# A fused attention and expert kernel: the squares of one frame on VectorE, and a new order of the attention's calls

**Profiler page.** The page is one execution under the profiler, slowest core; times in us unless marked ns, Lnnn a source line. Parts: engine busy times, 40 slices in busy tenths (PEclk is TensorE's granted clock), DMA queues, the critical chain, the costliest instruction groups (busy, mean ns, idle before and its releaser), DMA issues.

```text
span 519.5 us, 9890 instructions
## 1 busy us (share of the span) xinstructions
PE 453.2 (87%) x3712; PEld 409.6 (79%) x3712; DVE 347.5 (67%) x551; ACT 270.2 (52%) x425; POOL 43.2 (8%) x50
## 2 busy tenths in 40 slices
PE   0539999999930499999999989999999999999995
PEld 0327788899920499999999988999989999899994
DVE  2589898863260377767777776877747787478750
ACT  5999998573450366666666653343333333343312
POOL 3000000000047800000000000000030000200002
PEclk9969999999965599999999999999999999999999
DMA  8980000100023786576666672332333333220001
GB/s 320 423 351 2 5 3 3 3 3 3 3 71 137 258 276 190 188 220 198 203 196 186 197 220 87 94 119 91 92 121 107 106 96 109 92 70 1 0 1 63
DMA packets 27149, 63.75 MB, mean 123 GB/s; under 512 B 7894, under 2 KB 9430, under 8 KB 27100
## 3 DMA queue, kind: packets, MB, share of 16 engines
q1 hardware_dynamic: 25564, 58.34, 35.0%
q0 software_dynamic: 1536, 4.74, 2.4%
HBM read 58.28 MB, written 4.76 MB: 121 GB/s over the span
## 4 chain that ended last, share of the span: by engine, by line
PE 82%; DVE 5%; POOL 3%; DMA 3%; issue 3%; ACT 2%; SPq 0%; POOLq 0%; DVEq 0%; ACTq 0%
PE banks L1285 17%; PE banks L1283 17%; PE banks L1284 16%; PE banks L1293 8%; PE banks L1067 4%; PE banks L1294 4%; PE banks L1022 3%; POOL rows_by_slot L389 3%; PE banks L1090 2%; PE banks L1053 2%; PE banks L1093 2%; PE banks L1056 2%; PE banks L1103 1%; DMA th<-a_im_rows 1%; PE banks L1277 1%
## 5 line engine op out<-in xcount | busy, mean ns | idle before, releaser
L942 DVE TENSOR_TENSOR w_lo<-raw_early,w_hi 128x768 fp32r<-128x768 f32 x84 | 80.0, 957 | 30.4 <-ACT w_hi L597 29.4
L642 ACT ACTIVATE g_hi<-g_all 128x512 fp32r<-128x512 f32 x48 | 30.4, 634 | 118.7 <-DVE g_all L995 116.3
L597 ACT ACTIVATE w_hi<-raw_early 128x768 fp32r<-128x768 f32 x84 | 70.5, 844 | 31.9 <-PE banks L1294 31.7
L1283 PE MATMUL banks<-w_hi,g_hi 128*128 128x384 f32 x192 | 65.1, 339 | 0.5 <-DVE g_lo L997 0.5
L1285 PE MATMUL banks<-w_hi,g_lo 128*128 128x384 f32 x192 | 65.0, 339 | 0.0
L1284 PE MATMUL banks<-w_lo,g_hi 128*128 128x384 f32 x192 | 64.9, 338 | 0.0
L1293 PE MATMUL banks<-h_hi_lo,w_hi 128*128 128x448 f32 x192 | 63.9, 378 | 0.4 <-DVE h_hi_lo L958 0.4
L997 DVE TENSOR_TENSOR g_lo<-g_all,g_hi 128x512 fp32r<-128x512 f32 x48 | 33.3, 693 | 44.3 <-ACT g_hi L642 44.3
L1283 PE MATMUL banks<-ys_hi,w_hi 128*128 128x512 f32 x144 | 56.1, 389 | 1.4 <-DVE ys_lo L972 1.4
L1285 PE MATMUL banks<-ys_hi,w_lo 128*128 128x512 f32 x144 | 57.1, 397 | 0.0
L1284 PE MATMUL banks<-ys_lo,w_hi 128*128 128x512 f32 x144 | 56.8, 395 | 0.0
(11 more groups left out here) (146 smaller groups left out, 934.0 us busy)
## 6 DMA issues: line engine op xcount, KB each, us to landing
raw_early<-weights SPq DMA_DIRECT2D x84, 384.0 KB, 3.6
raw_late<-weights SPq DMA_DIRECT2D x28, 384.0 KB, 3.0
xq<-q_rows SPq DMA_DIRECT2D x3, 776.0 KB, 16.7
xq<-rows_by_slot SPq DMA_DIRECT2D x12, 194.0 KB, 4.2
kk<-k_rows SPq DMA_DIRECT2D x3, 768.0 KB, 18.1
vv<-v_rows SPq DMA_DIRECT2D x3, 768.0 KB, 19.5
aa<-a_re_rows SPq DMA_DIRECT2D x2, 768.0 KB, 10.6
th<-a_im_rows SPq DMA_DIRECT2D x2, 768.0 KB, 12.0
```

The costliest lines, as they stand in the source:

```text
L597: A(wh[:, slot, :], raw[slot], ACT.Copy).then_inc(w_hi, 1)
L642: A(gh[:, c % GBUF, :], gg[:, c % GBUF, :], ACT.Copy).then_inc(g_hi, 1)
L942: TT(wl[:, slot, :], raw[slot], wh[:, slot, :].bitcast(F32), ALU.subtract).then_inc(w_lo, 1)
L1283: MM(o, lhsT=whi, rhs=mhi, start=first, stop=False)
```

**Starting point.**

| what | value |
|---|---|
| median of 3 runs | 523.41 us (521.82 to 523.44) |
| profiled execution | 521.51 us, its span 519.5 us |
| mean granted TensorE clock | 0.956 |
| TensorE matmuls busy | 453.2 us (87%) |
| VectorE busy | 347.5 us (67%) |
| ScalarE busy | 270.2 us (52%) |

**Computes.**

```python
mag = np.sqrt(a_re * a_re + a_im * a_im)
scale = np.minimum(mag, 0.999) / (mag + 1e-06)
a_re_n, a_im_n = (a_re * scale, a_im * scale)
for t in range(S):
    ar, ai = (a_re_n[:, :, t, :, None], a_im_n[:, :, t, :, None])
    new_re = ar * S_re - ai * S_im
    new_im = ar * S_im + ai * S_re
    kv = np.einsum('bhd,bhe->bhde', k[:, :, t], v[:, :, t])
    S_re, S_im = (new_re + kv, new_im)
    y[:, :, t] = np.einsum('bhd,bhde->bhe', q[:, :, t], S_re)
```

**Modification.** VectorE gets a new function that squares both halves of part 2, called ahead of its first tangent; ScalarE's call for the same squares is gone, and its semaphore now counts part 3 alone. The calls of the attention stand in a new order on ScalarE, VectorE and TensorE. Three waits are new: the rotation of a group waits for the transposes four groups before it, the addition of a group to the state waits for its own rotation, and the state waits for what last read it.

```diff
@@ -174,7 +174,7 @@
         qkv_here = sem("qkv_here")
         consts, turn_consts, act_passed = sem("consts"), sem("turn_consts"), sem("act_passed")
         im_squared, re_squared, u_ready = sem("im_squared"), sem("re_squared"), sem("u_ready")
-        squared_later = sem("squared_later")
+        squared_later, squared_by_dve = sem("squared_later"), sem("squared_by_dve")
         logs_ready, inv_abs_ready, inv_ready, delta_ready = (
             sem("logs_ready"), sem("inv_abs_ready"), sem("inv_ready"), sem("delta_ready"))
         lnr_clipped, lnr_ready = sem("lnr_clipped"), sem("lnr_ready")
@@ -497,50 +497,49 @@
             logs(0)
             logs(1)
             inverses(0)
+            correction(0)
             inverses(1)
-            correction(0)
+            angle(0)
             correction(1)
-            angle(0)
+            exps(0, 0)
             angle(1)
-            squares(2)
-            exps(0, 0)
-            exps(0, 1)
             sin_cos(0, 0)
-            sin_cos(0, 1)
             logs(2)
             inverses(2)
+            exps(0, 1)
+            correction(2)
             q_evacuate(0, 2)
-            correction(2)
+            angle(2)
+            q_evacuate(0, 3)
+            sin_cos(0, 1)
+            y_evacuate(0, 0)
+            exps(1, 0)
             squares(3)
-            q_evacuate(0, 3)
-            angle(2)
+            exps(1, 1)
             q_evacuate(0, 4)
-            exps(1, 0)
+            logs(3)
             q_evacuate(0, 5)
-            y_evacuate(0, 0)
-            exps(1, 1)
-            logs(3)
+            inverses(3)
             q_evacuate(0, 6)
+            y_evacuate(0, 1)
+            correction(3)
             sin_cos(1, 0)
             q_evacuate(0, 7)
-            y_evacuate(0, 1)
-            inverses(3)
+            y_evacuate(0, 2)
+            sin_cos(1, 1)
+            q_evacuate(1, 0)
...
@@ -675,9 +674,17 @@
                 dve.wait_ge(re_squared, n + 1)
                 TT(part(t1, n), part(t1, n), part(lr, n), ALU.add).then_inc(u_ready, 1)
 
+            def re_im_squares(n):
+                dve.wait_ge(a_dma[n], 32)
+                TT(part(lr, n), part(th, n), part(th, n), ALU.mult)
+                TT(part(t1, n), part(aa, n), part(aa, n), ALU.mult).then_inc(squared_by_dve, 1)
+
             def squared_sum(n):
 
-                dve.wait_ge(squared_later, n - 1)
+                if n == 2:
+                    dve.wait_ge(squared_by_dve, 1)
+                else:
+                    dve.wait_ge(squared_later, n - 2)
                 TT(part(t1, n), part(t1, n), part(lr, n), ALU.add).then_inc(u_ready, 1)
 
             def scale(f, j):
@@ -733,6 +740,8 @@
                     dve.wait_ge(trig_ready, 2 * f + (j + 1))
                     dve.wait_ge(scaled, 2 * f + (j + 1))
                 dve.wait_ge(added, ROT_FREE + 8 * f + (g + 1 - 4))
+                if 8 * f + g >= 4:
+                    dve.wait_ge(transposed, 8 * f + (g + 1 - 4))
                 at = j * BW + b * UW + h * D
                 trig = cs[:, :, at:at + G4 * D].rearrange("p c (h d) -> p c h d", d=D)
                 for dst, src in ((qt, rows(f, j, b)), (kt, half(kk, f, j, b))):
@@ -762,6 +771,8 @@
                 c = slice((u % 2) * UW, (u % 2 + 1) * UW)
                 src, dst = (w0, w1) if u < 2 else (w1, w2)
                 dve.wait_ge(added, ROT_FREE + 8 * f + (2 * u + 2))
+                if f >= 1 and u < 2:
+                    dve.wait_ge(applied, QT_FREE + 8 * (f - 1) + (2 * u + 6))
                 TT(dst[:, c], UB[0:DP, 0:UW], src[:, c], ALU.add).then_inc(state_out, 1)
 
             def shift_state(f, b):
@@ -777,106 +788,107 @@
             abs_square(0)
             re_square(1)
             abs_square(1)
+            re_im_squares(2)
             tangent(0)
+            clip_log(0)
+            correct_log(0)
             tangent(1)
-            clip_log(0)
+            squared_sum(2)
             clip_log(1)
-            correct_log(0)
             correct_log(1)
-            squared_sum(2)
             phase(0, 0)
             scale(0, 0)
-            phase(0, 1)
-            scale(0, 1)
             rotate(0, 0)
             rotate(0, 1)
+            rotate(0, 2)
+            first_q_evacuate(0)
             k_evacuate(0, 0)
-            first_q_evacuate(0)
-            rotate(0, 2)
+            phase(0, 1)
             k_evacuate(0, 1)
+            rotate(0, 3)
+            state(0, 0)
             first_q_evacuate(1)
+            clip_log(2)
+            state(0, 1)
+            tangent(2)
+            k_evacuate(0, 2)
             mask_scores(0, 0)
-            k_evacuate(0, 2)
-            rotate(0, 3)
+            correct_log(2)
             mask_scores(0, 1)
-            tangent(2)
+            k_evacuate(0, 3)
+            mask_scores(0, 2)
+            scale(0, 1)
             rotate(0, 4)
-            clip_log(2)
-            k_evacuate(0, 3)
-            correct_log(2)
-            state(0, 0)
-            mask_scores(0, 2)
-            k_evacuate(0, 4)
             rotate(0, 5)
             rotate(0, 6)
+            carry_angle(1, 0)
+            k_evacuate(0, 4)
+            state(0, 2)
+            rotate(0, 7)
+            mask_scores(0, 3)
             squared_sum(3)
-            state(0, 1)
-            mask_scores(0, 3)
-            carry_angle(1, 0)
-            k_evacuate(0, 5)
             scale(1, 0)
             phase(1, 0)
-            rotate(0, 7)
+            k_evacuate(0, 5)
+            mask_scores(0, 4)
+            carry_angle(1, 1)
             k_evacuate(0, 6)
-            carry_angle(1, 1)
-            mask_scores(0, 4)
             mask_scores(0, 5)
-            state(0, 2)
-            rotate(1, 0)
-            rotate(1, 1)
-            k_evacuate(0, 7)
             phase(1, 1)
             hop_factors(1)
+            clip_log(3)
+            shift_state(0, 0)
...
@@ -1096,6 +1108,7 @@
 
             def add_group(f, g):
                 values_here(f, g)
+                pe.wait_ge(rot_ready, 8 * f + (g + 1))
                 if g % 2 == 0:
                     pe.wait_ge(state_out, U_FREE + 6 * f + (-1, 1, 2, 3)[g // 2])
                 for i in range(G4):
@@ -1128,132 +1141,132 @@
                 x.then_inc(logits_made, 1)
 
             L_sums(0, 0)
+            Th_sums(0, 0)
             L_sums(0, 1)
-            Th_sums(0, 0)
             Th_sums(0, 1)
             transpose_group(0, 0)
             transpose_group(0, 1)
-            score_group(0, 0)
-            transpose_group(0, 2)
-            score_group(0, 1)
-            apply_group(0, 0)
             add_group(0, 0)
-            transpose_group(0, 3)
-            score_group(0, 2)
             add_group(0, 1)
-            apply_group(0, 1)
-            transpose_group(0, 4)
-            L_sums(1, 0)
             add_group(0, 2)
             add_group(0, 3)
+            transpose_group(0, 2)
+            score_group(0, 0)
+            score_group(0, 1)
+            transpose_group(0, 3)
+            apply_group(0, 0)
+            score_group(0, 2)
+            apply_group(0, 1)
+            L_sums(1, 0)
             score_group(0, 3)
+            add_group(0, 4)
+            transpose_group(0, 4)
+            apply_group(0, 2)
+            add_group(0, 5)
+            L_sums(1, 1)
+            add_group(0, 6)
+            add_group(0, 7)
+            apply_group(0, 3)
+            Th_sums(1, 0)
             transpose_group(0, 5)
-            L_sums(1, 1)
-            apply_group(0, 2)
             score_group(0, 4)
-            Th_sums(1, 0)
             transpose_group(0, 6)
-            add_group(0, 4)
-            add_group(0, 5)
-            apply_group(0, 3)
             score_group(0, 5)
+            Th_sums(1, 1)
             transpose_group(0, 7)
             score_group(0, 6)
-            Th_sums(1, 1)
-            add_group(0, 6)
             apply_group(0, 4)
+            apply_group(0, 5)
+            L_sums(2, 0)
+            score_group(0, 7)
             transpose_group(1, 0)
-            apply_group(0, 5)
-            score_group(0, 7)
-            add_group(0, 7)
+            add_group(1, 0)
+            apply_group(0, 6)
+            add_group(1, 1)
+            score_group(1, 0)
             transpose_group(1, 1)
-            score_group(1, 0)
-            apply_group(0, 6)
+            apply_group(0, 7)
+            add_group(1, 2)
+            add_group(1, 3)
+            L_sums(2, 1)
...
```

More of the change, by code:

```diff
@@ L499, in _ @@
             inverses(0)
+            correction(0)
             inverses(1)
-            correction(0)
+            angle(0)
             correction(1)
-            angle(0)
+            exps(0, 0)
             angle(1)
-            squares(2)
-            exps(0, 0)
-            exps(0, 1)
             sin_cos(0, 0)
-            sin_cos(0, 1)
             logs(2)
             inverses(2)
+            exps(0, 1)
+            correction(2)
             q_evacuate(0, 2)
-            correction(2)
+            angle(2)
```

(190 more changed lines are left out.)

**After the run.** Run time went down by 0.62%.

| what | before | after |
|---|---|---|
| median, first comparison (6 runs each) | 523.33 us | 519.65 us (518.93 to 519.92) |
| ratio | | 0.9938 [0.9925, 0.9951] |
| ratio in a second comparison | | 0.9956 [0.9939, 0.9972] |
| profiled execution, its span | 521.51 us, 519.5 us | 518.93 us, 517.0 us |

The kernel is faster by 0.62% in one comparison and by 0.44% in the other, which is 3.2 and 2.3 us of some 523 us.

What follows compares the result with a forecast made beforehand. The prediction took ScalarE and VectorE together to bound the attention until about 70 us, then TensorE. Filling TensorE's gaps of 1.47, 1.05 and 0.99 us gave 523.4 - 3.5 = 519.9 us, range 516.8 to 523.6.

Steps and rivals of the forecast that it cites:

- ScalarE and VectorE bound the stretch to about 70 us, and TensorE is full from there: Attention: ScalarE and VectorE together bind until about 70 us, then TensorE never idles, so gains must come before 70 us.
- ScalarE gets one more table load for the half-wise order: ScalarE, first frame: handling half frames one after the other adds about one table load, 1.28 us.
- The first cosine near 27 us, rotations and transposes 4 to 5 us earlier: First frame's first half: cosine ends near 27 instead of 31.40 us; first rotations and transposes follow 4 to 5 us earlier.
- VectorE's pause takes the squares: VectorE's 4.68 us pause fits the second frame's two squaring passes but for a few tenths, if data lands by about 12 us.
- The second cosine near 44 us, the fifth rotation when it was: First frame's second half: cosine much later, near 44 us, meeting the fifth rotation about when it was made before.
- The sum, 3.5 us gained by filling TensorE's gaps: TensorE fills idle times of 1.47, 1.05 and 0.99 us in three 5 us stretches, gaining 3.5 us.
- The rival, that sums of the third frame stall the second frame's first transposes: TensorE: sums awaiting ScalarE's logs and inverses stall 4 to 5 us, about 525.5 us; slower by over 0.3%: chance 0.11.

**Why the prediction was right, and which of its terms was wrong.**

The forecast was 519.9 us (a gain of 3.5 us); the kernel took 519.65 us, with a ratio of 0.9938 and, in a second comparison, 0.9956 (3.2 and 2.3 us gained). The main cause of the gain is that ScalarE's 2.9 us of squares were taken from the stretch ahead of the first cosine while the new order starts the rotations within 0.6 us of that cosine's end, ahead of the second half's phase and scaling. The first rotation starts 4.7 us earlier (27.82 instead of 32.56 us), and the attention's last logits come 3.4 us earlier (142.28 instead of 145.71 us). Neither part does it alone. With only the squares moved to VectorE, in the old order, the ratio was 0.9997 [0.9983, 1.001]; with only the new order and the squares on ScalarE it was 0.9984 [0.9966, 1.0003]. That the squares' place matters in the new order isn't an effect of TensorE's clock alone: with the squares on ScalarE the executions with a mean granted clock of 0.958 or more took 519.43 to 521.01 us, those of the new kernel 518.01 to 519.92 us. Of the order, one piece is shown by itself: the second half's exponentials, sine and cosine are put off. With these right behind the first half's the kernel took 526.63 us, ratio 1.0083, and VectorE waited 6.42 us for ScalarE's later inverses of the second frame.

Point by point:

- **ScalarE and VectorE bound the stretch to about 70 us, and TensorE is full from there: held.** From 70 us on TensorE is busy 5.00 of 5 us at full clock in nearly every stretch, so what it is ahead by at 70 us lasts. This lead isn't one of every step: the second frame's first cosine was later than before (70.41 instead of 65.84 us), its second earlier (73.57 instead of 79.20). And the binding is not one engine's total. Leaving out 2.9 us of ScalarE's work at 50 us (the squares of the third frame) changed nothing that the time shows, ratio 0.9955; it became a wait of 3.24 us for TensorE's sums. Putting 2.9 us back ahead of the first cosine cost 0.28 to 0.46% (0.9984 against 0.9956 and 0.9938). Sooner transposes by TensorE made VectorE wait 3.13 us and ScalarE 2.25 us.
- **ScalarE gets one more table load for the half-wise order: held.** Its rows up to 105 us show 16 loads of 1283 ns against 15. The next activation starts 1.29 us after a load has started (16.67 and 17.96 us). The Trainium skill, page "ScalarE: Activation LUTs", section "What ACT_TABLE_LOAD costs", gives the same 1283 ns for the load but about 2.66 us for a switch with its drain; here the trace doesn't agree with the second figure, and the measured 1.3 us decides.
- **The first cosine near 27 us, rotations and transposes 4 to 5 us earlier: held.** 27.26 us, 4.7 us for the rotation, and 4.7 us for the transposes (28.90 instead of 33.63 us). The next limit is close: VectorE gets q, k and v only at 25.9 us and scales them until 27.7, so an earlier cosine would hardly have started the rotations sooner.
- **VectorE's pause takes the squares: held, and more loosely than thought.** They ran from 11.54 to 14.96 us, and the first tangent slipped from 14.66 to 14.88 us. Without them the ratio was 0.9945, and with them behind the pause, in the middle of VectorE's work, 0.9943: both as the new kernel. Behind the pause they filled, in part, VectorE's wait for q, k and v.
- **The second cosine near 44 us, the fifth rotation when it was: mis-sized.** The cosine ended at 46.26 us and the rotation started at 47.64 instead of 45.39 us, so of the first rotation's head start nothing was left at this one; the sixth to the eighth were ahead again (the last at 52.46 instead of 61.16 us). The step missed that ScalarE waits 1.61 us for TensorE's transposes of the third group, and that VectorE's queue holds the rotation until 47.6 us. Putting the angle behind that cosine, or those transposes sooner, made nothing faster (0.9967 and 0.9971).
- **The sum, 3.5 us gained by filling TensorE's gaps: this step was wrong, and that its total came out near is in part luck.** The gaps didn't shrink. From TensorE's first transposes to 70 us its idle time grew from 4.1 us to 6.4 us, and from the first transposes to the logits from 4.6 to 7.3 us. What was gained is the start: the 3.4 us at the logits are the head start of 4.7 us, less 2.7 us of further idle time, plus 1.4 us of less busy time (106.1 instead of 107.5 us between first transposes and logits). Of these 1.4 us, 0.6 are work that now stands ahead of the first transposes (8.1 instead of 7.6 us busy); where the rest comes from isn't shown. Removing gaps didn't pay where it was tried: with two copies of q made 1.4 us sooner, TensorE's idle time between 55 and 65 us fell from 3.1 to 1.3 us, the next wait grew, the clock fell to 0.66 behind it, and the ratio was 0.9964.
- **The rival, that sums of the third frame stall the second frame's first transposes: fell.** These sums waited only 0.53 us and filled a wait of TensorE for ScalarE's copy of q; from 70 us to the logits TensorE was idle for 0.9 us in all, against 0.5 before. With the sums moved behind the transposes, TensorE waited 1.91 us for that copy and the ratio was 0.9989 [0.9972, 1.0007], 0.33% above the new kernel's 0.9956.

Three microseconds less of attention reach the end nearly whole: the attention's end was 3.4 us earlier in the two traces and the spans differ by 2.5 us. Two executions of one kernel differ by as much as that 0.9 us (518.93 to 519.92 us in one comparison, 518.01 to 521.13 us in the other), so no cause is sought for it.

**What to carry to other kernels.**

Moving work off a busy engine pays only if the queues of the others are ordered to use it: here the move gave nothing alone, the order 0.2% alone (within the noise), and both 0.4 to 0.6%. Ask of each piece of work which wait ends last behind it: the same 2.9 us on the same engine was worth 1.5 to 2.4 us ahead of the first cosine and nothing measurable some 25 us later. With in-order queues that feed each other, idle time is no measure of gain; look at when the saturated engine is given its first work, and don't expect closed gaps to add up: a gap closed by itself mostly reappeared as the next queue's wait.

**What the runs showed of the hardware beyond that.**

With the third frame's squares on GpSimd, a pass of VectorE with both inputs in SBUF (128x768) took 3.51 instead of 0.96 us while a GpSimd pass with 2.75 us ran, and the next such pass took 1.64 us; passes that read PSUM took their usual 0.94 and 0.96 us meanwhile. The Trainium skill, page "SBUF — State Buffer", section "SBUF: two separate sides", says that GpSimd and a VectorE operation with two SBUF inputs hold a shared port pair as an exclusive lock for a whole instruction; the trace agrees, with 3.51 us being close to 0.96 + 2.75. GpSimd itself was no cheap helper: 2.75 and 3.46 us (both beside passes of VectorE) for squares of 128x1536 that took VectorE 1.76 and 1.75 us and ScalarE 1.47 us each.

TensorE's granted clock was at its lower level (0.50, that is 1.2 GHz) for most of 30 to 40 us in both kernels. In the old one it fell at about 30.4 us, during TensorE's wait of 7.02 us for the first rotations; in the new one at about 29.3 us, just behind such a wait of 2.59 us; in both it was back at full by about 40 us. In a faster execution of the new kernel (518.01 us) it was back by 36 us; with the order alone, it came back only at 44 us (stretches of 5 us, first the new kernel's faster execution, then the order alone):

```profile
35.00:40.00 5.00, 4.24 (x69) 4.09 (x68) 4.50 (x6) 4.35 (x8) 0.00 (x0) 0.93 0.45 175
```

```profile
40.00:45.00 5.00, 5.00 (x40) 4.91 (x38) 3.06 (x4) 3.33 (x4) 0.00 (x0) 0.59 0.01 3
```

The time of an execution goes with its mean granted clock: six executions of the new kernel took 518.01 and 518.69 us at 0.961 and 0.959, and 519.84 to 521.13 us at 0.952 to 0.955. With the third frame's sums moved it was 519.54 and 519.57 us at 0.963 and 0.959, and 522.69 to 523.59 us at 0.952. That is a spread as large as the effect under study, so a reader should compare medians of several executions, and traces only at like clocks.
